# A fused attention and routed-MLP kernel: six changes to the order of instructions on GpSimd, ScalarE and VectorE

### What does this kernel compute?

```python
keep = (pos[None, :] < n_sink) | ((rel >= 0) & (rel < window))
a = softmax(where(keep, (q @ k.T) / sqrt(D), -1e9))     # per batch and head
x = (a @ v)                      # to 3072 x 512
x = ((x @ w1) * (x @ w2)) @ w3 @ w_out
e = argmax(x @ w_gate + modality_bias[modality_id])
out = gate_w * (relu(x @ w1e[e]) @ w2e[e])
```

### Which lines change?

The order of instructions changes; none is added or taken out. In the loop, GpSimd's `own_v_sinks` moves from behind the products of expert rows 5 and 6 to the head of the round; ScalarE's copy `mlp_a(g, 0)` goes between two logit sums, and four of its logit sums move; VectorE's part of `take_v_sinks` moves from ahead of `mask_scores(tb, 0)` to behind `mlp_uT(g, 4)`, and `route_choice` to behind `sums(tb, 1)`. Before the loop, `fold_parts(1)`, `take_w3T(3)` and `w2_part(2)` come sooner; behind it, two parts of the first expert's second weight.

```diff
--- before.py
+++ after.py
@@ -1001,11 +1001,11 @@
             def next_tile(t):
                 if t.i + 1 < QB:
                     carry_keys(t)
-                if t.i == 1:
-                    own_v_sinks(t.b)
 
             for g in range(GROUPS - 1):
                 ta, tb, tc = (group_tile(g + 1, j) for j in range(GT))
+                if tb.i == 1:
+                    own_v_sinks(tb.b)
                 next_tile(ta)
                 if g > 0:
                     for e in range(4):
@@ -1690,9 +1690,9 @@
 
             fold_parts(0)
             exps(t[0], 0)
-            exps(t[0], 1)
             fold_parts(1)
             take_w3T(3)
+            exps(t[0], 1)
 
             fold_parts(2)
             take_q(t[1])
@@ -1724,8 +1724,8 @@
             take_x(t[2])
             w2_part(0)
             w2_part(1)
+            w2_part(2)
             mlp_x(t[2])
-            w2_part(2)
             fold_parts(7)
             w2_part(KD - 1)
 
@@ -1733,8 +1733,9 @@
                 ta, tb, tc = (group_tile(g + 1, j) for j in range(GT))
                 if g > 0:
                     logit(g - 1, 0, 2)
+                mlp_a(g, 0)
+                if g > 0:
                     logit(g - 1, 1, 2)
-                mlp_a(g, 0)
                 exps(ta, 0)
                 if g > 0:
                     exps(ta, 1)
@@ -1750,17 +1751,18 @@
                 if g > 0:
                     logit(g - 1, 5, 0)
                     logit(g - 1, 5, 1)
+                    logit(g - 1, 5, 2)
                 scale_q(tb)
                 if g > 0:
-                    logit(g - 1, 5, 2)
+                    logit(g - 1, 6, 0)
                 mlp_uT(g, 2)
                 mlp_a(g, 3)
                 take_x(ta)
-                if g > 0:
-                    for j in range(GT):
-                        logit(g - 1, 6, j)
                 if tb.i == 1 and tb.b > 0:
                     take_v_sinks(tb.b)
+                if g > 0:
+                    logit(g - 1, 6, 1)
+                    logit(g - 1, 6, 2)
                 mlp_uT(g, 3)
                 mlp_a(g, 4)
                 exps(tb, 0)
@@ -2325,10 +2327,10 @@
             mask_scores(t[0], 0)
             mask_scores(t[0], 1)
 
+            fold_parts(1)
             sums(t[0], 0)
+            take_w3T(3)
             sums(t[0], 1)
-            fold_parts(1)
-            take_w3T(3)
 
             take_probsT(t[0], 0)
             take_probsT(t[0], 1)
@@ -2392,18 +2394,18 @@
                 mlp_u(g, 2)
                 mlp_uT(g, 2)
                 sum_x(ta)
-                if tb.i == 1:
-                    take_v_sinks(tb.b)
                 mask_scores(tb, 0)
                 mlp_u(g, 3)
                 mlp_uT(g, 3)
                 mask_scores(tb, 1)
                 sums(tb, 0)
                 mlp_u(g, 4)
+                sums(tb, 1)
                 if g > 0:
                     route_choice(g - 1)
-                sums(tb, 1)
                 mlp_uT(g, 4)
+                if tb.i == 1:
+                    take_v_sinks(tb.b)
                 turn_q(tc)
                 mlp_u(g, 5)
                 if g > 0:
@@ -2466,6 +2468,7 @@
             unit_h(0, 2, 2)
             take_rank(g)
             route_place(g)
+            unit_w2(0, 1, 2)
             unit_h(0, 2, 3)
 
             ve.wait_ge(count_full, 1)
@@ -2512,9 +2515,8 @@
             op(ve.tensor_copy(region_2[:, 0:E], region_of[0:1, :]))
             done()
             ve.tensor_copy(ends_i[:, :], mark_e).then_inc(ends_known, 1)
-            unit_w2(0, 1, 2)
+            unit_w2(0, 1, KD - 1)
             unit_h(0, 2, 4)
-            unit_w2(0, 1, KD - 1)
 
             op(ve.tensor_reduce(pairs_of, tiles_a[:, :, 1::2], AX.X, ALU.add))
             op(ve.tensor_reduce(odd_tiles, tiles_a[:, :, 0::2], AX.X, ALU.add))
```

### What does the profiler show before the change?

The page is one execution under the profiler, slowest core; times in us unless marked ns, Lnnn a source line. Parts: engine busy times, 40 slices in busy tenths (PEclk is TensorE's granted clock), DMA queues, the critical chain, the costliest instruction groups (busy, mean ns, idle before and its releaser), DMA issues.

```text
span 894.3 us, 21529 instructions
## 1 busy us (share of the span) xinstructions
PE 862.1 (96%) x7340; PEld 777.8 (87%) x7340; DVE 650.6 (73%) x1427; ACT 448.9 (50%) x1135; POOL 363.6 (41%) x433
## 2 busy tenths in 40 slices
PE   7999999899999899999899999999999999999996
PEld 6788998798998798998898997988899999999994
DVE  6676768676887686888676885436977777777774
ACT  3445445544645545654635645534155555555555
POOL 2441247547647647747736836521110000000001
PEclk9999999999999989999989999999999999999999
DMA  8654734224134223143224241242582111611111
GB/s 231 194 162 151 236 97 116 83 79 121 61 105 125 90 80 113 55 119 114 86 80 122 58 133 37 60 166 82 144 262 57 47 47 51 230 47 47 47 48 36
DMA packets 100935, 94.38 MB, mean 106 GB/s; under 512 B 52078, under 2 KB 75120, under 8 KB 100848
## 3 DMA queue, kind: packets, MB, share of 16 engines
q1 hardware_dynamic: 95648, 79.33, 30.2%
q0 software_dynamic: 4192, 13.66, 4.1%
q10 hardware_dynamic: 1008, 0.27, 0.1%
HBM read 67.73 MB, written 25.58 MB: 104 GB/s over the span
## 4 chain that ended last, share of the span: by engine, by line
PE 55%; DVE 15%; issue 9%; POOL 7%; ACT 6%; SPq 3%; DMA 3%; POOLq 0%; DVEq 0%; ACTq 0%
PE acc_b L374 4%; PE acc_b L376 4%; PE acc_b L375 3%; PE acc_a L374 3%; PE acc_a L375 3%; PE acc_a L376 3%; ACT scores L1565 3%; PE misc L368 3%; PE misc L370 3%; PE misc L369 3%; PE attn L368 2%; PE attn L370 2%; PE attn L369 2%; DVE scores L2102 2%; POOL product_a L994 2%
## 5 line engine op out<-in xcount | busy, mean ns | idle before, releaser
L942 POOL TENSOR_TENSOR scores<-scores,row_inv 128x256 f32<-128x256 f32 x96 | 66.9, 717 | 122.5 <-DVE row_inv L2116 122.5
L1064 POOL DMA_INDIRECT out<-row_out,ids_i x24 | 25.4, 1057 | 220.2 <-DVE row_out L2296 210.3
L374 PE MATMUL acc_b<-xT_w,w 128*128 128x384 f32 x256 | 90.4, 353 | 12.6 <-DVE ab L2168 11.6
L1539 ACT ACTIVATE ew<-raw_e 128x1024 fp32r (+1 forms) x92 | 93.4, 1051 | 12.9 <-issue 10.9
L374 PE MATMUL acc_a<-xT_w,w 128*128 128x384 f32 x256 | 89.8, 351 | 1.1 <-issue 0.6
L376 PE MATMUL acc_b<-xT_w,w 128*128 128x384 f32 x256 | 88.4, 345 | 0.0
L375 PE MATMUL acc_b<-xT_w,w 128*128 128x384 f32 x256 | 88.4, 345 | 0.0
L375 PE MATMUL acc_a<-xT_w,w 128*128 128x384 f32 x256 | 87.0, 340 | 0.0
L376 PE MATMUL acc_a<-xT_w,w 128*128 128x384 f32 x256 | 86.9, 339 | 0.0
L1565 ACT ACTIVATE scores<-scores,neg_max 128x132 f32<-128x132 f32 x192 | 75.1, 394 | 18.0 <-DVE neg_max L2106 18.0
L994 POOL TENSOR_TENSOR product_a<-row_out,gate_rows 128x512 f32<-128x512 f32 x42 | 55.3, 1317 | 46.8 <-ACT row_out L1539 35.7
(11 more groups left out here) (407 smaller groups left out, 2976.5 us busy)
## 6 DMA issues: line engine op xcount, KB each, us to landing
raw_e<-in_moe_w SPq DMA_DIRECT2D x24, 512.0 KB, 8.2
raw<-in_moe_w SPq DMA_DIRECT2D x16, 512.0 KB, 5.9
gate_rows<-gate_T SPq DMA_DIRECT2D x30, 256.0 KB, 4.2
v_nat<-in_v SPq DMA_DIRECT2D x24, 256.0 KB, 3.0
x_mid<-x_out SPq DMA_DIRECT2D x24, 256.0 KB, 2.1
x_in<-x_mid SPq DMA_DIRECT2D x24, 256.0 KB, 2.7
x_in<-routed SPq DMA_DIRECT2D x96, 64.0 KB, 2.0
q_nat<-in_q SPq DMA_DIRECT2D x80, 64.0 KB, 2.3
```

Of the source, the lines that this page charges most:

```text
L374: pe.matmul(o, w_hi, x_hi, start=start, stop=False, skip_group_check=True)
L942: pool.tensor_tensor(p, p, row_inv[:, at].unsqueeze(2).broadcast_to([P, 4, HALF]), ALU.mult).then_inc(probs_normal, 1)
L1539: return act.activation(o, i, ACT.Copy)
```

### What were the times without the change?

| What | Value |
|---|---|
| median of 3 runs | 896.42 us (894.73 to 896.85) |
| the profiled execution: its own time, its span | 895.96 us, 894.3 us |
| busy share PE, DVE, ACT, POOL | 96%, 73%, 50%, 41% |
| us from issue to landing, k_nat DMAs (64 KB) between 275 and 300 us | 2.0 |
| PE busy and granted clock, 143 to 213 us (round 1) | 66.02 of 70, 0.95 |
| 213 to 278 us (round 2) | 63.96 of 65, 1.00 |
| 278 to 348 us (round 3) | 66.32 of 70, 0.95 |
| 348 to 414 us (round 4) | 65.50 of 66, 1.00 |
| 414 to 484 us (round 5) | 65.99 of 70, 0.95 |

### Faster or slower?

About level: a run takes 0.35% more time than it did.

The changed kernel takes 898.27 us (median of 15 runs, 896.43 to 900.38) against 895.29 us (892.01 to 898.54) for the kernel before: a ratio of 1.0035, 95% interval 1.0023 to 1.0048. It is slower by about 3 us. The profiled execution has a span of 898.7 us (894.3 before) and a mean clock of 0.987, the same clock as before.

The account below looks back on a forecast made before the run. PE was taken to bound the kernel. From 896.4 us, 7.3 for new stops (some 19 against 11.6 removed), plus 1 to 2 for later probabilities, less 1 for other reorders, gave 904 us, range 890 to 911.

Parts of the forecast that it names:

- the old stop: PE's waits in rounds 1, 3 and 5 for acc_b, which VectorE frees late: 11.6 us, about 20 with the clock, go.
- the new stop: PE waits before mlp_a(g, 1) in rounds 1, 3 and 5 as own_v_sinks awaits its loads: 7.2, 5.5, 6.2 us.
- The loads' landing: Round 3: the twelve sinks' loads, issued until 288.52, land 2.0 us later, at about 290.5.
- The key copies: Round 3, GpSimd behind own_v_sinks: the key copies take 1.84 us, as in the kernel before.
- The logit sum: Round 3, ahead of ScalarE's copy of the first accumulator: the logit sum takes 0.8 us.
- the clock cancels: Rounds 1, 3 and 5: the clock falls behind new stops as behind old ones, an estimated 2.8 us each, so no net cost.
- later probabilities: Rounds 1, 3 and 5: GpSimd stays about 1 us later relative to PE, adding 1 to 2 us in the sum.
- the moves ahead of and behind the loop: Reorders at the start, w2_part and those at the end move waits of at most 1 us, nearly cancelling; 1 us off.
- The other side: Sinks' loads land early enough, or new stops are too short for the clock to fall: about 880 us; faster 0.15.

### Why the prediction named the right mechanism and missed the time

**The main cause.** GpSimd's `own_v_sinks`, which masks the sinks' values that twelve small DMAs load, costs 18 us at the head of rounds 1, 3 and 5, because GpSimd then waits 5.3 to 7.5 us for loads whose last issue ends only 1.4 to 1.6 us before it may go on, with the products that ScalarE and in the end TensorE need queued behind it. With that one move undone the changed kernel took 880.31 us instead of 898.27 (the kernel before 895.29). With the place kept and the loads issued about 5 us sooner it took 884.74 us. The rest of the change is a gain of about 15 us (880.31 us against 895.41 for the kernel before beside it), most of which came from VectorE's later part of `take_v_sinks`, the split of the same values: alone it took the kernel before to 882.96 us. The net of the two is the 3 us that were measured.

**Right: the old stop goes.** The forecast said that TensorE's 11.6 us of stops for its second accumulator, which VectorE frees, and the lower clock behind them, some 20 us, would go. That wait is gone from the trace of the changed kernel. What the forecast did not separate is which move removes it. With VectorE's later `take_v_sinks` alone 0.3 us of it stayed; with the earlier `own_v_sinks` alone 5.2 us stayed, and the kernel took 909.99 us. Nor did all of the 20 us come back: VectorE's move alone gave 12.4 us, as 3.6 us of waits for GpSimd's probabilities and some smaller ones came in their place.

**Right: the new stop, its place and its chain.** The forecast was that GpSimd would wait for the loads, that the first product and with it ScalarE's copy of the first accumulator would be late, and that TensorE would stop ahead of the second block of products, `mlp_a(g, 1)`. All of this appears in that order. The Trainium skill, in "TensorE: Matmul & The Clock Gate", section "Architectural detail: the array is 16× 32×32, not 1× 128×128", says that ScalarE and VectorE take their queues in strict order, and GpSimd its cores' queues likewise. The trace agrees: in round 1 ScalarE idled for 8.94 us behind a logit sum that could not start, the last 6.9 us of them with the accumulator that it had to copy complete (its last matmul ended at 151.47).

**Wrong: the size of the new stop.** This is the step that failed. The sum had about 19 us for three stops (7.2, 5.5 and 6.2); they measured 14.1 us (5.96, 3.61 and 4.55). The forecast of about 7.6 us more than before rests on that term, and 4.8 us less of it leaves about 3, which is what was measured. Three of its parts were too long, by 0.6, 0.9 and 0.2 us of the 1.9 us that round 3's stop was short of the forecast (counted from the loads' issue, TensorE also came to it 0.2 us later):

- The loads' landing was put 2.0 us behind the end of the last issue, a figure of larger loads counted from their issue. GpSimd could go on 1.42 us behind it in rounds 1 and 3 (153.76 to 155.18 in round 1) and 1.59 us in round 5.
- The key copies were priced at 1.84 us, as they ran before. They took 0.91 us (156.16 to 157.07), while VectorE stood idle. The Trainium skill, in "SBUF — State Buffer", section "Who interferes with whom", says that GpSimd's only pair of ports is shared with VectorE. The trace fits: the two copies took 0.61 and 0.40 us against 1.07 and 0.85 in the kernel before, where VectorE was at work at the same time; the same two copies for a later tile of that round, at 306.28 us with VectorE idle, took 0.61 and 0.40 us in the kernel before as well.
- The logit sum was priced at 0.8 us, with the read of its accumulator. The copy began 0.63 us behind its start.

**Right: the clock cancels.** The forecast had the lower clock behind the new stops cost what it had cost behind the old ones, 2.8 us each. The granted clock over rounds 1, 3 and 5 is 0.95 before and after; the time at 0.50 behind a stop costs 2.5, 2.8 and 3.1 us before and 2.7, 2.6 and 2.4 us after. Where the stops were short or gone it came back: with the loads ahead the mean clock was 0.996, with `own_v_sinks` far back 0.999, against 0.987.

**Small terms.** The forecast added 1 to 2 us for later probabilities; that wait fell, from 1.5 to 0.7 us. It had no term for VectorE's later `route_choice`, the choice of each token's expert. The later choice brought 2.8 us of waits ahead of the ranking matmul; with it put back the wait for the probabilities was 2.8 us, 1.3 us more than before the change, about what had been forecast, and the time was 897.35 us against 898.27, a difference inside the intervals. The 1 us that the sum took off for the moves ahead of and behind the loop has no row of its own. The moves ahead of the loop and behind it were not run by themselves; the 1.0 us wait for the low part of w2 is no longer among the longest waits.

**The other side.** The strongest way to a faster kernel was named as loads that land early enough, or stops too short for the clock to fall, at about 880 us. It was not the case of the change, but it was the right alternative: with the loads issued about 5 us sooner it is 884.74 us, with 3.7 us of stops left; behind the longest of them, 1.97 us, the clock was still at half for about 3.4 us.

### What carries over to other kernels?

Moving an instruction earlier on an engine that works in order also moves its waits ahead of everything behind it: before doing so, look up when its inputs land, not only when its consumer wants them. If the consumer blocks other work, move the consumer behind that work first; here the later `take_v_sinks` on VectorE alone was worth 12 us (895.41 to 882.96). A chain priced from rows in which a neighbouring engine was busy can come out too long if the new wait idles that neighbour: here two copies on GpSimd took 0.91 us in place of 1.84.

### What did the runs show of the hardware?

With `own_v_sinks` behind GpSimd's four products at the start of the round (887.84 us), a VectorE subtraction with both operands in SBUF, which takes 0.56 us as a rule, took 4.28, 4.21 and 4.21 us in rounds 1, 3 and 5. In round 1 it began at 156.41 us, while GpSimd ran seven instructions without a gap from 154.63 to 160.27 us. It did not get in between two of them, though each took 0.6 to 1.3 us; it finished 0.42 us behind the last. With `own_v_sinks` far back (880.31 us) GpSimd had gaps of 0.3 us; the same subtraction began in one and took its usual 0.56 us, and GpSimd's pair of multiplications behind it took 1.97 us in place of 1.19. The Trainium skill, in "SBUF — State Buffer", section "Who interferes with whom", says that a VectorE instruction with two inputs in SBUF contends with a GpSimd instruction that reads SBUF, and that the one that comes second is blocked rather than slowed. The trace agrees, and shows that the block can last over several instructions. It need not: in the same kernel with `own_v_sinks` far back such a subtraction met a row of products on GpSimd without a gap, at 160.72 us, got in behind one of them and took 1.43 us, and the next product took 1.62 us where its like takes 1.3. What decides between the two was not tested. The price of the long block: with one more GpSimd instruction of 1.04 us ahead of the multiplications, TensorE stood still for up to 2.25 us a round.
